# A chunked attention kernel with two expert layers: k's transposes moved up in TensorE's order

## The diff under test

In `chunk` of TensorE's program, the call that transposes k of chunk n+3 moves from behind the cross terms to directly behind the state's product, ahead of the scores. Nothing else is changed.

```diff
                 if n + 1 < B * NC and (n + 1) % NC < NC - 1:
                     state(n + 1)
+                if n + 3 < B * NC:
+                    keys(n + 3)
                 if n + 1 < B * NC:
                     scores(n + 1)
                 pe.wait_ge(s_x, n + 2)
...
                                   QT[n % RING][heads, 2 * a + half, :], start=(a == 0), stop=False,
                                   skip_group_check=True)
                     last.then_inc(s_cross, 1)
-                if n + 3 < B * NC:
-                    keys(n + 3)
                 pe.wait_ge(s_vd, n + 1)
                 pe.wait_ge(s_pt, n + 1)
```

## The computation

```python
batch, n_heads, seq, head_dim = (4, 8, 576, 64)
scores = scale * np.matmul(q, k.transpose(0, 1, 3, 2))
gamma = 1.0 - 2.0 ** (-5.0 - np.arange(H, dtype=np.float32))
rel = pos[:, None] - pos[None, :]
Dmat = np.where(rel >= 0, gamma[:, None, None] ** rel[None, :, :], 0.0)
ret = scores * Dmat[None, :, :, :]
attn_out = np.matmul(ret, v)
...
x = np.ascontiguousarray(attn_out.transpose(0, 2, 1, 3)).reshape(B * S, H * D)
x = _moe_ref(x, ...)        # N, D, E, F = 2304, 512, 8, 1024: out += P[:, e] * (relu(x @ w1[e]) @ w2[e])
return _moe2_ref(x, ...)    # the same sizes, one expert per token
```

## Baseline

| | |
|---|---|
| time, median of 3 runs | 1921.8 us (1920.54 to 1921.82) |
| profiled execution, its own time | 1920.09 us |
| its span in the profile | 1918.3 us |
| granted TensorE clock, mean | 0.992 |
| TensorE busy with matmuls | 1872.7 us, 98% |
| VectorE, GpSimd, ScalarE busy | 1203.2, 1092.3, 657.8 us |
| TensorE busy in 20 to 40, 60 to 80 us | 14.18, 14.81 us of 20 |
| TensorE busy in 140 to 160 us | 20.00 us of 20 |
| granted clock in 20 to 40, 40 to 60, 60 to 80, 80 to 100 us | 0.91, 0.84, 0.99, 0.86 |

### Profiler output for the unedited kernel

The page is one execution under the profiler, slowest core; times in us unless marked ns, Lnnn a source line. Parts: engine busy times, 40 slices in busy tenths (PEclk is TensorE's granted clock), DMA queues, the critical chain, the costliest instruction groups (busy, mean ns, idle before and its releaser), DMA issues. The chain is left out here.

```text
span 1918.3 us, 33504 instructions
## 1 busy us (share of the span) xinstructions
PE 1872.7 (98%) x12142; PEld 1682.9 (88%) x12142; DVE 1203.2 (63%) x2215; ACT 657.8 (34%) x1150; POOL 1092.3 (57%) x938
## 2 busy tenths in 40 slices
PE   7789999999999999999999999999999999999997
PEld 6679999999999999999999999999999998888997
DVE  4577775565567778785565677777765565533534
ACT  2443343333334333333333433333333332322221
POOL 5656666666678666666666776666666663211111
PEclk8999999999999999999999999999999999999999
DMA  5423444444454322222222132222223222412742
GB/s 173 146 73 121 154 154 149 154 157 150 152 172 138 99 67 83 67 83 67 66 74 69 55 99 67 77 72 66 88 88 98 99 72 105 154 44 67 261 178 71
DMA packets 123151, 207.54 MB, mean 108 GB/s; under 512 B 8798, under 2 KB 58334, under 8 KB 123040
## 3 DMA queue, kind: packets, MB, share of 16 engines
q1 hardware_dynamic: 118000, 190.51, 29.8%
q0 software_dynamic: 5040, 15.51, 2.4%
HBM read 157.85 MB, written 49.19 MB: 108 GB/s over the span
## 5 line engine op out<-in xcount | busy, mean ns | idle before, releaser
L1302 DVE SCALAR_TENSOR_TENSOR acc<-pair,Pw,acc 128x512 f32<-128x512 f32 x516 | 386.1, 751 | 233.5 <-PE pair L1640 222.1
L1640 PE MATMUL pair<-W2H,HL 128*128 128x512 f32 x1152 | 450.6, 391 | 0.0
L1639 PE MATMUL pair<-W2L,HH 128*128 128x512 f32 x1152 | 450.4, 391 | 0.0
L1638 PE MATMUL pair<-W2H,HH 128*128 128x512 f32 x1152 | 449.7, 390 | 0.5 <-DVE acc L1296 0.5
L616 POOL TENSOR_TENSOR W1L<-w1raw,W1H 128x512 fp32r<-128x512 f32 (+1 forms) x190 | 191.3, 1029 | 327.0 <-ACT W1H L786 327.0
L1615 PE MATMUL pair<-XHa,W1H 128*128 128x384 f32 x960 | 321.8, 335 | 0.6 <-DVE c L1275 0.3
L1619 PE MATMUL pair<-XHa,W1L 128*128 128x384 f32 x960 | 321.4, 335 | 0.0
L1617 PE MATMUL pair<-XLa,W1H 128*128 128x384 f32 x960 | 321.3, 335 | 0.0
L809 ACT ACTIVATE HH<-c 128x384 fp32r<-128x384 f32 x288 | 150.8, 526 | 488.3 <-PE pair L1640 324.2
L1640 PEld LDWEIGHTS pair<-W2H,HL 128*128 128x128 f32 x1152 | 216.3, 188 | 45.2
L1638 PEld LDWEIGHTS pair<-W2H,HH 128*128 128x128 f32 x1152 | 216.6, 188 | 43.0 <-DVE acc L1296 0.7
(11 more groups left out here) (214 smaller groups left out, 2945.0 us busy)
## 6 DMA issues: line engine op xcount, KB each, us to landing
w1raw<-in_moe_w SPq DMA_DIRECT2D x96, 512.0 KB, 4.4
w2raw<-in_moe_w SPq DMA_DIRECT2D x96, 512.0 KB, 3.7
sorted_rows<-blank SPq DMA_DIRECT2D x147, 257.0 KB, 3.4
Wa<-in_moe_w SPq DMA_DIRECT2D x7, 2048.0 KB, 8.3
Wb<-in_moe_w SPq DMA_DIRECT2D x7, 2048.0 KB, 9.1
QKV<-qkv SPq DMA_DIRECT2D x36, 384.0 KB, 3.1
nxt<-sorted_rows POOLq DMA_DIRECT2D x23, 257.0 KB, 3.0
Wa<-in_moe_w SPq DMA_DIRECT2D x4, 512.0 KB, 3.5
```

Source lines behind the costliest of these rows:

```text
L1302: ins = nc.vector.scalar_tensor_tensor(tile, psum, weight, tile, ALU.mult, ALU.add)
L1638: mm(dst, HH[:, h, tok], W2H[s][:, m, :], start=(m == 0), stop=False)
L1639: mm(dst, HH[:, h, tok], W2L[s][:, m, :], start=False, stop=False)
L1640: last = mm(dst, HL[:, h, tok], W2H[s][:, m, :], start=False, stop=(m == 1))
```

## On the chip

The kernel needs nearly the same time, 0.43% less.

| | before | after |
|---|---|---|
| time, median of 8 runs each on the same chips | 1919.87 us | 1911.42 us |
| ratio of after to before | | 0.9957, 95% interval 0.9942 to 0.9971 |
| profiled execution: span, granted clock | 1918.3 us, 0.992 | 1908.9 us, 0.996 |
| TensorE's waits for ScalarE's copy SK, before the state's product | 13.7 us, 28 times | 3.4 us, 5 times |
| TensorE's waits labelled issue, first 122 us | 14.3 us, 14 times | 17.9 us, 19 times |

The account below looks back on a forecast made before the run. The prediction took TensorE with one ScalarE copy to bound attention and TensorE nearly all the rest: 13.7 us of wait, less about 3 and about 2, gives about 9 us, so 1912.5 us, range 1906 to 1920.

Parts of the forecast that it names:

- the wait for one copy: In attention, TensorE idles 0.47 us of each 2.24 us chunk until ScalarE's copy frees the bank; 13.7 us in 28 chunks.
- 0.70 us earlier: In attention, transposes ahead of scores and cross terms start ScalarE's copy about 0.70 us earlier, hiding the 0.47 us wait entirely.
- TensorE's own work, about 1.77 us, will set the chunk: In attention, with the copy hidden, a chunk takes TensorE's own work of about 1.77 us instead of 2.24 us.
- Xf comes next: In attention, the next wait is the cross terms' for the Xf copy, ending 53.09; they would start just after, at 53.33.
- The sum: Over the kernel: 13.7 us of wait, less about 3 and about 2, leaves a gain of about 9 us.
- less 3 for waits that stay: In attention, about 3 us are not won, in chunks where ScalarE is busy or the Xf copy comes late.
- less 2 at the start of the expert layer: Where the expert layer starts, about 2 us are given back because VectorE and GpSimd must have x and weights split.
- The way to the other side: In attention, late loads or Xf copies and denser issue stalls cost 0.2 us net per chunk: about 1929 us; slower had 0.06.

## Review

### Why the prediction was right, and what its sum left out

The main cause was the forecast one, the wait for one copy, which fell by 10.3 us; the size was right in part by luck. In the old order ScalarE's copy of the state's product and the transposed k started only when TensorE was nearly through its chunk, and TensorE waited for it; with the transposes moved up the copy runs beside TensorE's other products. The wait fell from 13.7 to 3.4 us and the undisturbed chunk from 2.25 to 1.80 us. Runs of variants support it from both sides. Work that nothing uses, put behind each chunk, lengthened the chunk by 0.10 us in the old order and by 0.78 us in the new, where it took back the whole gain. With the copy stretched from 0.60 to 1.29 us in the new order the wait rose from 3.4 to 7.4 us, and the kernel took 0.9983 of the old one's time instead of 0.9957: 60% of the gain was gone, with a clock that had fallen too.

**Which part of the move matters.** The prediction let the copy start 0.70 us earlier, past scores and cross terms. With the transposes past the cross terms alone the ratio was 0.9962, the same within the intervals. About 0.45 us earlier was enough.

**"TensorE's own work, about 1.77 us, will set the chunk".** The number was right (1.80), but two errors cancelled in it. By the starts of the rows the old order's wait was 0.68 us of a chunk and not 0.47, since the next product starts 0.25 us after the start of the one before it and not at its end. And 0.24 us came back: the transposes used to run while the cross terms drained, and now TensorE stands still for 0.17 us before the product with v in most chunks. 2.24 less 0.68 and plus 0.24 is 1.80 us. A loop takes just as long: the product with v at 16.10 us, the output copy Xf at 16.62, the cross terms at 17.06, and at 17.90 the next product with v, which must wait until the cross terms have drained. The last two chunks of attention show it, even in the kernel before: they have no state's product and no transposes left to do, and take 1.80 us all the same, with up to 0.49 us of waiting for Xf (L1573 is the product with v, L1561 the cross terms):

```profile
111.63 0.46 PE L1573 MATMUL pair<-PT,VD 64*64 64x64 f32 x16 [0.17 <-PE pair L1561]
...
112.59 0.68 PE L1561 MATMUL pair<-QT,ST 64*64 64x64 f32 x16 [0.15 <-ACT Xf L762]
...
113.43 0.46 PE L1573 MATMUL pair<-PT,VD 64*64 64x64 f32 x16 [0.17 <-PE pair L1561]
...
114.39 0.68 PE L1561 MATMUL pair<-QT,ST 64*64 64x64 f32 x16 [0.49 <-ACT Xf L762]
...
115.24 0.46 PE L1573 MATMUL pair<-PT,VD 64*64 64x64 f32 x16 [0.17 <-PE pair L1561]
```

The prediction had seen that Xf comes next and gave it a small slack, 0.24 us; the slack is zero.

**The sum.** It took the 13.7 us of wait, less 3 for waits that stay, less 2 at the start of the expert layer: 9 us, measured 8.4. The two subtractions were about right in size. 3.4 us of wait stayed. 1.4 us were lost after attention, but not for the reason given, that VectorE and GpSimd must have x and the weights split: TensorE's wait for x fell there, from 1.2 to 0.5 us, and what grew was a wait labelled issue, from 0.2 to 1.5 us. Three larger terms stood at nothing. The waits before the product with v grew by 4.3 us (0.5 to 4.8). The waits labelled issue grew by 2.3 us inside attention (14.1 to 16.4). So all of TensorE's waits in attention together fell by only 4.5 us (31.6 to 27.1), while attention ended 10.8 us earlier. The third term, the clock, worked the other way. That the missing terms cancelled so that 9 met 8.4 was luck.

**The issue waits** take up a part of whatever happens to the chunk, in both directions. With 0.22 us less of copy in the old order the wait fell by 5.3 us, the issue waits rose by 5.2 and the time stayed (1920.92 beside 1920.96 us); with 0.44 us more of copy the wait rose by 12.4 us, the issue waits fell by 7.5 and the time rose by 4.5 us.

**The clock.** In the first 120 us the mean granted clock was 0.90 before and 0.96 after; counted at its half level of 1.2 GHz, that is about 24 us before and 10 us after. A chunk mostly at the half level took 3.26 us in the kernel before where 2.24 is usual. The low stretches of attention begin near stalls: of six before, four begin within 1 us of the end of an issue wait of 1.25 us or more. But an issue wait of 1.41 us before and three of 1.36 to 1.41 us after have no such stretch behind them; the longest in the new order's attention (2.27 us) has one. Why the new order has fewer is not shown. The page "TensorE: Matmul & The Clock Gate" of the Trainium skill, in its part on the clock gate, says that the clock has just these two levels and follows how busy the engine has been; the trace agrees as to the levels (its clock records hold 1.0 and 0.5 and nothing between). What it is worth can be estimated in two ways, neither of them an experiment. Among runs of the same kernel, a mean clock that is higher by 0.001 goes with 0.8 us less (a line through the runs of all kernels, each about its own mean); from 0.992 to 0.995 that makes 2 to 3 us of the 8.4. And by the rows, a chunk of 3.26 us at the half level loses about 1.0 us, and the two profiled executions differ by 14 us at that level: about 4 us of their 9.4. So between a quarter and a half of the gain came with the clock, a term that the prediction didn't have, and the rest is what the waits show. The clock alone doesn't carry the gain: with TensorE kept busy by unused products the old order's clock rose by 0.002 and the kernel got slower, 1925.92 beside 1922.07 us, and the new order's was 0.996 and the kernel took 1922.19 us.

**Why the new order keeps 0.17% with the copy stretched to 1.29 us.** For one thing, only 4 of the 10.3 us of wait came back. Why not more is a reading of the traces and wasn't isolated. In the new order the copy starts early in the chunk, so a stall in the scores, the cross terms or the product with v lets it finish: of a stall in the changed kernel that ended at 23.76 us, 1.36 us long, the copy from 22.08 to 22.68 lay partly inside. In the old order the copy starts after nearly all places where TensorE stalls, so wait and stall add up. The sum of both kinds of waits was 29.9 us before, 30.2 with the short copy and 35.0 with the long one in the old order, but 23.2, 18.6, 19.2 and 19.0 us in the new order with copies of 0.60, 0.79, 1.04 and 1.29 us.

**The way to the other side** (a late load of q, k and v now holds the scores up too, and denser stalls) was half there: the stalls did grow, by 3.6 us in all, a third of what the wait gave. No wait of the moved transposes for a load was seen.

**What the issue waits are.** The kept traces say more than their label. In the first 122 us of the ten kernels there are 138 of them, and every one ends 1.2 to 1.7 us after the end of a DMA transfer of 16 KB of the kind "instruction". Counted in TensorE's product rows, they stand 124 rows apart or a multiple of it, give or take 3. The kernels with unused products have four more rows in a chunk, and their waits still come at these counts, so at other places of the program. Between 10 and 110 us the profile has 21 such transfers before and 22 after, for 2623 and 2747 rows, which is one for each 125 rows (transfers, MB and share of the DMA engines' time, before and then after):

```profile
q8 instruction: 21, 0.34, 1.3%
...
q8 instruction: 22, 0.36, 1.5%
```

The reading that fits all this is that TensorE stands still where it has used up a block of instructions and the next has only just arrived. In the changed kernel, from 17.2 to 50.4 us, such a transfer starts every 4.1 us, which is 2.7 us for the 80 rows of a chunk, and not 1.80. By that reading the arrival of instructions sets the pace there and no longer the copy, which is why much of the shorter chunk didn't reach the end. No run changed the supply of instructions alone, so the reading isn't proven and its price stays open.

### What to carry to other kernels

When one engine waits for another's copy, look at what stands in its queue between the last producer of the copied data and the wait: work that the copy doesn't need belongs behind the producer. Then ask what the moved work was hiding where it stood (here the drain of the cross terms) and which loop comes next. And don't price a removed wait at its full length where the same engine also has stalls of another kind: here they took up a fifth to all of what a wait gave or cost, and the waits before the product with v took more. For stalls labelled issue, count the engine's instructions between them and look for the instruction transfers before them.

### What the runs showed that was not expected

- The price of more, smaller copies on ScalarE. One copy of 512 elements a row took 0.60 us; the same data in four, eight and twelve copies took 0.79, 1.04 and 1.29 us, about 0.063 us for each further one, though a copy of 128 elements alone shows as 0.28 us. Copies in a row overlap; their shown durations don't add up.
- Two 128x128 products among 64x64 products that run in quarters of the array took 0.78 us of a chunk, where the rows of the routed layer had promised 0.46.
- All 138 waits labelled issue in the first 122 us of the ten kernels follow a 16 KB instruction transfer, 1.2 to 1.7 us after its end, once in each 124 rows or a multiple of that.
- Where a wait was lengthened by 12.4 us, stalls of another kind shrank by 7.5 us, so a wait's total in the profile isn't its price.
